# Every product on 64 rows of TensorE, in pairs that run on both halves of the array

## The chip, the cores and the metric

The kernel runs on one core of one Trainium2 chip. The metric is the time of one execution on the device, in microseconds (us). Before the change the median of three runs was 2407.49 us (2407.31 to 2407.69).

## The reference

x is 4 x 4096 x 192 in float32. Three stages follow each other. First a causal convolution over the sequence with 7 taps: the 192 channels belong to 8 heads of 24, and each head has its own taps, a softmax of 7 weights. Then two feed-forward layers with 192 channels outside and 2048 hidden values inside, over all 16384 tokens:

```
x = conv(x, softmax(weight))                    # 16384 x 192
h = x @ w_in_1;  x = (h - tanh(h)) @ w_out_1    # 192 -> 2048 -> 192
h = max(x @ w_in_2, 0);  y = (h * h) @ w_out_2  # 192 -> 2048 -> 192
```

## The kernel before

**Tiles and precision.** The tokens are cut into 32 tiles of 512. Channels and hidden values lie on partitions, tokens along the free axis. A 128-row block of hidden values is a block, there are 16 of them, and two make a step, so each layer has 8 steps per tile. Each number is split into a rounded part (hi) and the rest of it (lo), both in float32r, and a product is the sum hi*hi + lo*hi + hi*lo.

**Into the hidden layer** (`into_hidden`, lines 290 to 305). For a block, four products on all 128 rows (lines 276 to 279: 128 channels in three products, and 64 channels on the lower half together with their low part on the upper half, `a_rest`) and one product on 64 rows (line 287, `a_twin`). Each call does two steps: the whole products of the first, then four 64-row products (two blocks of the first step, then two of the second; of each two one sits on rows 0 to 63 and one on rows 64 to 127, and they write different banks of `ph`), then the whole products of the second step. So there is one stretch of 64-row products per two steps.

**The hidden values.** `ph` is two buffers of two banks. ScalarE computes act (tanh or relu, line 424), VectorE makes g (lines 579, 581), ScalarE rounds it to g_hi (lines 435, 437), and VectorE subtracts to g_lo (line 588). Both g_hi and g_lo have 4 buffers.

**Out of the hidden layer.** Layer 1 (`out_of_hidden_1`, lines 307 to 324) takes five 128-row products of 512 columns per block, into banks 0 and 1 of `py`. Layer 2 (`out_of_hidden_2`, lines 326 to 344) is turned round: the activations are the weights, 128 tokens at a time, and w_out moves through: 384 columns for g_hi (line 340) and 192 for g_lo (line 342), eight such couples per step, in all four banks of `py`. Its result has tokens on partitions and leaves in one DMA per tile (line 205).

**Order of the work.** It is written out by hand. A round (`round_of`) has layer 1 of tile t and layer 2 of tile t-1, 16 steps; the products out of a couple of steps come after the products into the next couple. Rounds 0, 1 and 31 are written out, rounds 2 to 30 are one loop (lines 402, 560, 704). In the start-up VectorE also convolves tile 1, and GpSimd splits the weights meanwhile (lines 244 to 266). Between layers ScalarE copies `py` out with the swapped halves (`copy_mid`), VectorE adds (`sum_mid`, line 632); for the result it is `copy_res` and `sum_res` (line 640). x is loaded in squares of 32 (line 176) and turned by VectorE (line 612). The convolution is on VectorE too (line 624), in fixed slots of the round.

Of the kernel before, what the change touches and what calls it, by code (L numbers as in the profile page):

```python
# [53 lines left out]
G_BUFS = 4  # L54


def conv_ffn_ffn(nc, x, weight, w_in_1, w_out_1, w_in_2, w_out_2, out):
# [21 lines left out]

    x_rows = x.rearrange("b s d -> (b s) d")  # L80
# [5 lines left out]
    with ExitStack() as ctx:  # L86
# [3 lines left out]
        def sem(name):  # L90
# [6 lines left out]
        out_columns = [[slice(0, P), slice(P, 2 * P), slice(2 * P, 2 * P + REST), slice(2 * P + REST, 2 * channels)],  # L97
                       [slice(0, P), slice(channels, channels + P), slice(P, channels),
                        slice(channels + P, 2 * channels)]]
# [26 lines left out]
        mid, mid_swap = raw_in[:, 1], raw_in[:, 0, 0]  # L126
        res_low, y_out = raw_out[:, 0], raw_out[:, 1]
# [26 lines left out]
        mid_copied = sem("mid_copied")  # L154
# [3 lines left out]
        res_copied = sem("res_copied")  # L158
        res_ready = sem("res_ready")
        y_stored = sem("y_stored")  # L160

        h_ready = sem("h_ready")
# [5 lines left out]
        N_COPIED, N_CONV, N_X = 4, 2 * (taps - 1), 2 * (P // SQUARE) * DMA  # L168

# [9 lines left out]
        def _(sp):  # L179
# [42 lines left out]
            sp.wait_ge(y_stored, DMA * tiles)  # L222
# [3 lines left out]
        def _(pool):  # L226
# [17 lines left out]
            for n in range(2 * quarters):  # L244
# [3 lines left out]
                hi_main, lo_main, hi_rest, lo_rest = out_columns[layer]  # L248
# [21 lines left out]
        def _(pe):  # L270
            def whole_products(layer, j, ops, first):
                hi, lo, rest, w = a_hi[ops], a_lo[ops], a_rest[ops], win[layer]
                for b in range(PER_STEP):
                    dst = ph[:, j % 2, b]
                    f = slice((PER_STEP * j + b) * P, (PER_STEP * j + b + 1) * P)
                    nc.tensor.matmul(dst, w[:, 0, f], hi[:], start=first, stop=False)  # L276
                    nc.tensor.matmul(dst, w[:, 1, f], hi[:], start=False, stop=False)  # L277
                    nc.tensor.matmul(dst, w[:, 0, f], lo[:], start=False, stop=False)  # L278
                    mm = nc.tensor.matmul(dst, w[:, 2, f], rest[:], start=False, stop=not first)  # L279
                return mm  # L280
# [135 lines left out]
        def _(sc):  # L416
# [92 lines left out]
            def round_of(t, base):  # L509
                peeled = isinstance(t, int)  # L510
                for k in range(2 * steps):
# [7 lines left out]
                    elif k == 0:  # L519
                        round_mid(t - 1)  # L520
# [214 lines left out]
```

## Time and profile before

| what | us |
|---|---|
| median of 3 runs | 2407.49 |
| the profiled execution, its own time | 2408.09 |
| its span, first to last instruction | 2406.1 |
| TensorE, products (PE) | 2363.9 busy, 98% |
| TensorE, weight loads (PEld) | 1896.7 busy, 79% |
| VectorE (DVE) | 1670.3 busy, 69% |
| ScalarE (ACT) | 1287.4 busy, 54% |
| GpSimd (POOL) | 66.8 busy, 3% |

Busy time is the time in which at least one instruction of the engine is under way. Products overlap in their pipeline, so the mean duration of one (about 396 ns for 512 columns) is longer than the distance from one to the next; the distance is read from the starts in the timeline. The mean granted clock of TensorE was 0.997 of full speed.

### The profile page before, as it was taken

What the parts mean: (1) busy time and instruction counts of PE and PEld (TensorE: products, weight loads), DVE (VectorE), ACT (ScalarE), POOL (GpSimd) and SP (SyncE); (2) the same over time, 40 slices, a digit from 0 to 9 for tenths busy, and PEclk for the clock granted to TensorE, in tenths of its full rate; (3) what the DMA queues carried; (4) which work ended last, traced back from release to release, by engine and by line L of the source; (5) the groups of instructions that cost most, each with busy time, mean ns of one, the idle gap of its engine ahead of it and who ended that gap; (6) DMA issues with size and microseconds to landing.
All of it is one profiled execution on the core that took longest, in us unless ns stands there. A gap on an engine that the chain in (4) does not pass through costs nothing.

```text
span 2406.1 us, 31568 instructions
## 1 busy us (share of the span) xinstructions
PE 2363.9 (98%) x11780; PEld 1896.7 (79%) x11780; DVE 1670.3 (69%) x1702; ACT 1287.4 (54%) x1544; POOL 66.8 (3%) x55
## 2 busy tenths in 40 slices
PE   4999999999999999999999999999999999999999
PEld 3688878888778888788887788887888877888878
DVE  7776766676766767676767667676767676676755
ACT  3555555555555555555555555555555555555554
POOL 8200000000000000000000000000000000000000
PEclk9999999999999999999999999999999999999999
DMA  6000000000000000000000000000000000000000
GB/s 143 15 16 1 15 15 15 15 1 15 15 15 15 15 0 15 15 15 15 0 15 15 15 15 15 0 15 15 15 15 0 15 15 15 15 15 4 3 7 14
DMA packets 158754, 36.95 MB, mean 15 GB/s; under 512 B 136209, under 2 KB 156689, under 8 KB 158737
## 3 DMA queue, kind: packets, MB, share of 16 engines
q1 hardware_dynamic: 156624, 36.46, 7.1%
q10 hardware_dynamic: 2112, 0.26, 0.1%
q8 instruction: 11, 0.18, 0.0%
q14 instruction: 7, 0.05, 0.0%
HBM read 24.12 MB, written 12.58 MB: 15 GB/s over the span
## 4 chain that ended last, share of the span: by engine, by line
PE 97%; DVE 2%; ACT 0%; issue 0%; DMA 0%; SPq 0%; DVEq 0%
PE py L340 17%; PE ph L276 12%; PE ph L278 10%; PE ph L277 10%; PE ph L279 10%; PE py L342 7%; PE ph L287 7%; PE py L322 5%; PE py L321 5%; PE py L323 5%; PE py L319 5%; PE py L320 5%; DVE conv L624 1%; DVE g_lo L588 1%; DVE g L579 0%
## 5 line engine op out<-in xcount | busy, mean ns | idle before, releaser
L424 ACT ACTIVATE act<-ph 128x1024 f32<-128x1024 f32 x512 | 524.1, 1024 | 653.4 <-PE ph L287 632.8
L588 DVE TENSOR_TENSOR g_lo<-g,g_hi 128x1024 fp32r<-128x1024 f32 x512 | 633.4, 1237 | 158.1 <-ACT g_hi L418 135.4
L340 PE MATMUL py<-wout,g_hi 128*128 128x384 f32 x2048 | 589.5, 357 | 0.0
L342 PE MATMUL py<-wout,g_lo 128*128 128x192 f32 x2048 | 511.7, 250 | 0.0
L581 DVE SCALAR_TENSOR_TENSOR g<-ph,act 128x1024 f32<-128x1024 f32 x256 | 312.9, 1222 | 256.2 <-ACT act L424 256.2
L579 DVE TENSOR_TENSOR g<-ph,act 128x1024 f32<-128x1024 f32 x256 | 312.7, 1222 | 218.2 <-ACT act L424 216.1
L276 PE MATMUL ph<-a_hi,win 128*128 128x512 f32 x1024 | 436.2, 426 | 27.8 <-DVE a_rest L600 27.8
L418 ACT ACTIVATE g_hi<-g 128x1024 fp32r<-128x1024 f32 x256 | 271.8, 1062 | 255.1 <-DVE g L579 253.3
L278 PE MATMUL ph<-a_lo,win 128*128 128x512 f32 x1024 | 406.5, 397 | 0.0
L279 PE MATMUL ph<-a_rest,win 128*128 128x512 f32 x1024 | 406.4, 397 | 0.0
L277 PE MATMUL ph<-a_hi,win 128*128 128x512 f32 x1024 | 406.3, 397 | 0.0
L342 PEld LDWEIGHTS py<-wout,g_lo 128*128 128x128 f32 x2048 | 390.7, 191 | 5.8
L340 PEld LDWEIGHTS py<-wout,g_hi 128*128 128x128 f32 x2048 | 384.6, 188 | 5.7
L276 PEld LDWEIGHTS ph<-a_hi,win 128*128 128x128 f32 x1024 | 193.1, 189 | 150.4 <-issue 121.2
L624 DVE SCALAR_TENSOR_TENSOR conv<-x_turn,taps_of,conv 128x512 f32<-128x512 f32 x384 | 283.6, 780 | 0.5 <-ACT conv L446 0.2
L437 ACT ACTIVATE g_hi<-act 128x1024 fp32r<-128x1024 f32 x256 | 271.9, 1062 | 7.2
L279 PEld LDWEIGHTS ph<-a_rest,win 128*128 128x128 f32 x1024 | 193.4, 189 | 46.6
L278 PEld LDWEIGHTS ph<-a_lo,win 128*128 128x128 f32 x1024 | 193.3, 189 | 45.6
L277 PEld LDWEIGHTS ph<-a_hi,win 128*128 128x128 f32 x1024 | 194.5, 190 | 29.3
L319 PE MATMUL py<-g_hi,wout 128*128 128x512 f32 x512 | 203.0, 396 | 0.0
L320 PE MATMUL py<-g_hi,wout 128*128 128x512 f32 x512 | 202.8, 396 | 0.0
L321 PE MATMUL py<-g_hi,wout 128*128 128x512 f32 x512 | 202.6, 396 | 0.0
(53 smaller groups left out, 1685.8 us busy)
## 6 DMA issues: line engine op xcount, KB each, us to landing
x_squares<-in_x SPq DMA_DIRECT2D x252, 64.0 KB, 2.2
out_y<-raw_out SPq DMA_DIRECT2D x32, 384.0 KB, 2.7
raw_out<-in_moe_w_out SPq DMA_DIRECT2D x8, 384.0 KB, 4.3
raw_in<-in_moe_w_in SPq DMA_DIRECT2D x8, 256.0 KB, 3.4
raw_in<-in_moe_w_in SPq DMA_DIRECT2D x16, 128.0 KB, 4.0
x_squares<-in_x ACTq DMA_DIRECT2D x4, 64.0 KB, 2.8
taps_raw<-in_weight SPq DMA_DIRECT2D x1, 0.2 KB
```

Of the source, the lines that this page charges most:

```text
L276: nc.tensor.matmul(dst, w[:, 0, f], hi[:], start=first, stop=False)
L277: nc.tensor.matmul(dst, w[:, 1, f], hi[:], start=False, stop=False)
L278: nc.tensor.matmul(dst, w[:, 0, f], lo[:], start=False, stop=False)
L279: mm = nc.tensor.matmul(dst, w[:, 2, f], rest[:], start=False, stop=not first)
L319: nc.tensor.matmul(py[:, 0], w[:, f, 0:P], hi, start=first, stop=False)
L320: nc.tensor.matmul(py[:, 0], w[:, f, P:2 * P], hi, start=False, stop=False)
L321: nc.tensor.matmul(py[:, 1], w[:, f, 2 * P:2 * channels], hi, start=first, stop=False)
L340: nc.tensor.matmul(py[:, c, 0:2 * channels], g_hi[:, j % G_BUFS, toks], wout[1][:, f, :], start=f == 0, stop=False)
L342: mm = nc.tensor.matmul(py[:, c, 0:channels], g_lo[:, j % G_BUFS, toks], wout[1][:, f, 0:channels], start=False, stop=f == blocks - 1)
L424: nc.scalar.activation(act[:, j % 2], src, ACT.Relu if layer else ACT.Tanh).then_inc(act_ready, 1)
L581: ins = nc.vector.scalar_tensor_tensor(out=g[:, j % 2], in0=src, scalar=0.0, in1=act[:, j % 2], op0=ALU.max, op1=ALU.mult)
L588: nc.vector.tensor_tensor(g_lo[:, j % G_BUFS], g[:, j % 2], g_hi[:, j % G_BUFS].bitcast(F32), ALU.subtract).then_inc(g_lo_ready, 1)
```

## The change

All products of both layers are on 64 rows, issued as pairs: one on rows 0 to 63 (`low`), one on rows 64 to 127 (`high`), into different banks.

Into the hidden layer, block 0 and block 1 of a step cross over: in `into_hidden_a` the five pieces of block 0 run on the low half and those of block 1 on the high half, in `into_hidden_b` the other four 64-row pieces of each run on the other half. Between the two parts stand the products out of the step three before (LAG = 3). Out of the hidden layer both layers have one form: six pairs for the first 128 channels into banks 0 and 1 of `py`, four pairs for the rest and its low part into banks 2 and 3. Each half has its own sum, so ScalarE copies banks 0 and 2 out (`copy_out`), VectorE adds banks 1 and 3 (`sum_out`), and then the halves of the second group are added across (`swap_mid` and `sum_mid`, `swap_res` and `sum_res`). TensorE waits for `out_summed` before it starts the next sum in `py`. The result of layer 2 has channels on partitions now; VectorE turns it in squares of 32 (`turn_y`), and it leaves in six DMAs per tile. The diff, with lines of it left out; most of what it removes is in the functions above:

```diff
+LAG = 3
...
+    def end_1(t):
+        return 1 if isinstance(t, int) and t == 0 else 2 * t
+    def end_2(t):
+        if isinstance(t, int) and t == last:
+            return 2 * last + 2
+        return 2 * t + 3
...
-        mid, mid_swap = raw_in[:, 1], raw_in[:, 0, 0]
-        res_low, y_out = raw_out[:, 0], raw_out[:, 1]
+        mid = sb("mid", [P, 2, TILE])
+        res, y_squares = raw_in[:, 0], raw_in[:, 1]
+        swaps = raw_out.rearrange("p a c d -> p (a c d)")
+        mid_swap, res_swap = swaps[:, 0:TILE], swaps[0:REST, TILE:2 * TILE]
...
             def store_y(t):
-                sp.wait_ge(res_ready, 2 * (t + 1))
-                rows = out[bass.ds(t * TILE, TILE), :].rearrange("(c p) d -> p c d", p=P)
-                sp.dma_start(rows, y_out).then_inc(y_stored, DMA)
+                for k in range(channels // SQUARE):
+                    if k % (P // SQUARE) == 0:
+                        sp.wait_ge(y_turned, 2 * t + 1 + k // (P // SQUARE))
+                    part, row = divmod(k * SQUARE, P)
+                    rows = out[bass.ds(t * TILE, TILE), k * SQUARE:(k + 1) * SQUARE]
+                    src = y_squares[row:row + SQUARE, part].rearrange("p (s d) -> p s d", d=SQUARE)
+                    sp.dma_start(rows.rearrange("(s p) d -> p s d", p=SQUARE), src).then_inc(y_stored, DMA)
...
+            def pieces(ops):
+                return ((0, a_hi[ops]), (1, a_hi[ops]), (0, a_lo[ops]), (2, a_rest[ops]), (3, a_twin[ops]))
+            def columns(j, b):
+                return slice((PER_STEP * j + b) * P, (PER_STEP * j + b + 1) * P)
+            def into_hidden_a(layer, j, n, split=None, tile=None, ops=None, first_use=False):
                 if not (isinstance(n, int) and n < 2):
                     pe.wait_ge(g_ready, n - 1)
                 if first_use:
                     pe.wait_ge(weights_ready, 3 * (layer * quarters + j // q_steps) + 1)
                 if split is not None:
                     pe.wait_ge(split, 2 * tile + 2)
+                w = win[layer]
+                for i, (part, moving) in enumerate(pieces(layer if ops is None else ops)):
+                    mm_0 = nc.tensor.matmul(ph[:, j % 2, 0], w[low, part, columns(j, 0)], moving[low, :],
+                                            start=i == 0, stop=False)
+                    mm_1 = nc.tensor.matmul(ph[:, j % 2, 1], w[high, part, columns(j, 1)], moving[high, :],
+                                            start=i == 0, stop=False)
+                mm_0.then_inc(h_half, 1)
+                mm_1.then_inc(h_half, 1)
+            def into_hidden_b(layer, j, n, ops=None):
+                pe.wait_ge(h_half, 2 * n + 2)
+                w = win[layer]
+                for i, (part, moving) in enumerate(pieces(layer if ops is None else ops)[:4]):
+                    mm_1 = nc.tensor.matmul(ph[:, j % 2, 1], w[low, part, columns(j, 1)], moving[low, :],
+                                            start=False, stop=i == 3)
+                    mm_0 = nc.tensor.matmul(ph[:, j % 2, 0], w[high, part, columns(j, 0)], moving[high, :],
+                                            start=False, stop=i == 3)
+                mm_1.then_inc(h_ready, 1)
+                mm_0.then_inc(h_ready, 1)
...
+            def out_of_hidden(layer, j, n, before=None, first_use=False):
                 if first_use and j % q_steps == 0:
+                    q = quarters - 1 if layer and j == 4 else j // q_steps
+                    pe.wait_ge(weights_ready, 3 * (layer * quarters + q + 1))
                 pe.wait_ge(g_lo_ready, n + 1)
+                w, s = wout[layer], j % G_BUFS
+                first, final = j == 0, j == steps - 1
+                if before is not None:
+                    pe.wait_ge(out_summed, 2 * before - 1)
+                for i, (b, col, g_part) in enumerate(((0, 0, g_hi), (0, P, g_hi), (1, 0, g_hi), (1, P, g_hi),
+                                                      (0, 0, g_lo), (1, 0, g_lo))):
+                    f, toks = PER_STEP * j + b, slice(b * TILE, (b + 1) * TILE)
+                    mm_0 = nc.tensor.matmul(py[:, 0], w[low, f, col:col + P], g_part[low, s, toks],
+                                            start=first and i == 0, stop=final and i == 5)
+                    mm_1 = nc.tensor.matmul(py[:, 1], w[high, f, col:col + P], g_part[high, s, toks],
+                                            start=first and i == 0, stop=final and i == 5)
+                if final:
+                    mm_0.then_inc(out_main, 1)
+                    mm_1.then_inc(out_main, 1)
+                if before is not None:
+                    pe.wait_ge(out_summed, 2 * before)
+                for i, (b, g_part) in enumerate(((0, g_hi), (1, g_hi), (0, g_lo), (1, g_lo))):
+                    f, toks = PER_STEP * j + b, slice(b * TILE, (b + 1) * TILE)
+                    mm_0 = nc.tensor.matmul(py[:, 2], w[low, f, 2 * P:2 * channels], g_part[low, s, toks],
+                                            start=first and i == 0, stop=final and i == 3)
+                    mm_1 = nc.tensor.matmul(py[:, 3], w[high, f, 2 * P:2 * channels], g_part[high, s, toks],
+                                            start=first and i == 0, stop=final and i == 3)
+                mm_0.then_inc(g_used, 1)
+                mm_1.then_inc(g_used, 1)
...
+                for k in range(2 * steps):
+                    layer, j, n = k // steps, k % steps, base + k
+                    split, tile = ((in_split, t), (mid_split, t - 1))[layer] if j == 0 else (None, None)
+                    into_hidden_a(layer, j, n, split, tile, first_use=peeled and t == layer)
+                    if k < LAG:
+                        out_of_hidden(0 if peeled and t == 1 else 1, steps - LAG + k, n - LAG,
+                                      first_use=peeled and t == 1)
+                    elif k < steps + LAG:
+                        out_of_hidden(0, k - LAG, n - LAG, before=2 * t - 1 if k == LAG else None)
                     else:
+                        out_of_hidden(1, k - LAG - steps, n - LAG, before=end_1(t) if k == LAG + steps else None,
+                                      first_use=peeled and t == 1)
+                    into_hidden_b(layer, j, n)
...
+            for k in range(steps):
+                split, tile = (in_split, 0) if k == 0 else (None, None)
+                into_hidden_a(0, k, k, split, tile, first_use=True)
+                if k >= LAG:
+                    out_of_hidden(0, k - LAG, k - LAG, first_use=True)
+                into_hidden_b(0, k, k)
...
+            for k in range(steps + LAG):
+                n = step_2(last) + k
                 if k < steps:
+                    split, tile = (mid_split, last) if k == 0 else (None, None)
+                    into_hidden_a(1, k, n, split, tile, ops=0)
+                if k < LAG:
+                    out_of_hidden(1, steps - LAG + k, n - LAG)
+                else:
+                    out_of_hidden(1, k - LAG, n - LAG, before=end_2(last - 1) if k == LAG else None)
+                if k < steps:
+                    into_hidden_b(1, k, n, ops=0)
...
+            def copy_out(end, steps_done, dst):
+                sc.wait_ge(out_main, 2 * end)
+                copy(dst[:, 0], py[:, 0], out_copied)
+                sc.wait_ge(g_used, 2 * steps_done)
+                copy(dst[:, 1], py[:, 2], out_copied)
             def copy_mid(t):
                 if not (isinstance(t, int) and t == 0):
                     sc.wait_ge(mid_split, 2 * t)
+                copy_out(end_1(t), step_1(t) + steps, mid)
+            def swap_mid(t):
+                sc.wait_ge(out_summed, 2 * end_1(t))
                 if isinstance(t, int) and t == 0:
                     sc.wait_ge(weights_ready, 3 * 2 * quarters)
+                copy(mid_swap[low, :], mid[high, 1], mid_swapped)
+                copy(mid_swap[high, :], mid[low, 1], mid_swapped)
...
+                copy_out(end_2(t), step_2(t) + steps, res)
+            def swap_res(t):
+                sc.wait_ge(out_summed, 2 * end_2(t))
+                copy(res_swap[:], res[high, 1], res_swapped)
...
+                    else:
+                        if k == 0:
+                            round_mid(t - 1)
+                        if k == 2:
+                            swap_res(t - 2)
                     if k == 5 and not (peeled and t == last):
                         copy_x(t + 1)
+                    if k == 10:
+                        swap_mid(t)
                     if k == 13:
                         if peeled and t == last:
                             round_mid(t, ops=0)
                         else:
                             round_in(t + 1)
                     round_g(layer, j, base + k)
+                    if k == LAG - 2:
+                        if peeled and t == 1:
+                            copy_mid(0)
+                        else:
+                            copy_res(t - 2)
+                    if k == steps + LAG - 2:
                         copy_mid(t)
...
+            def sum_out(end, dst):
+                for part in range(2):
+                    ve.wait_ge(out_copied, 2 * end - 1 + part)
+                    nc.vector.tensor_tensor(dst[:, part], py[:, 2 * part + 1], dst[:, part],
+                                            ALU.add).then_inc(out_summed, 1)
             def sum_mid(t):
+                ve.wait_ge(mid_swapped, 2 * t + 2)
+                nc.vector.tensor_tensor(mid[:, 1], mid[:, 1], mid_swap[:], ALU.add).then_inc(mid_ready, 1)
             def sum_res(t):
+                ve.wait_ge(res_swapped, t + 1)
+                nc.vector.tensor_tensor(res[low, 1], res[low, 1], res_swap[:], ALU.add).then_inc(res_ready, 1)
+            def turn_y(t, part):
+                if part == 0:
+                    if not (isinstance(t, int) and t == 0):
+                        ve.wait_ge(y_stored, N_Y * t)
+                    ve.wait_ge(out_summed, 2 * end_2(t) - 1)
+                else:
+                    ve.wait_ge(res_ready, t + 1)
+                rows = low if part else slice(0, P)
+                nc.vector.transpose(y_squares[rows, part], res[rows, part]).then_inc(y_turned, 1)
...
+                        if k == LAG - 2:
+                            sum_out(end_1(0), mid)
+                        if k == 3:
                             sum_mid(0)
+                    else:
+                        if k == LAG - 2:
+                            sum_out(end_2(t - 2), res)
+                        if k == 2:
+                            sum_res(t - 2)
                         if k == 4:
+                            turn_y(t - 2, 0)
+                            turn_y(t - 2, 1)
                     if k == 3 and not (peeled and t == last):
                         turn_x(t + 1, 0)
                         turn_x(t + 1, 1)
+                    if k == 5:
+                        low_operands(1, mid, mid_rounded, mid_split, t - 1)
                     if k in conv_slots and not (peeled and t == last):
                         i = 2 * conv_slots.index(k)
                         conv_steps(t + 1, range(i, i + 2))
+                    if k == steps + LAG - 2:
+                        sum_out(end_1(t), mid)
+                    if k == (11 if peeled and t == last else 13):
+                        sum_mid(t)
                     if k == 14:
                         if peeled and t == last:
                             low_operands(0, mid, mid_rounded, mid_split, t)
                         else:
                             low_operands(0, conv, in_rounded, in_split, t + 1)
                     low_g(j, base + k)
...
+            sum_out(end_2(last), res)
+            turn_y(last, 0)
             sum_res(last)
+            turn_y(last, 1)
```

## Rows read from the trace of the kernel before

**Rows 1.** The page, busy time of each engine (share of the span), xinstructions:
```profile
PE 2363.9 (98%) x11780; PEld 1896.7 (79%) x11780; DVE 1670.3 (69%) x1702; ACT 1287.4 (54%) x1544; POOL 66.8 (3%) x55
```
**Rows 2.** The page, the chain that ended last, by engine:
```profile
PE 97%; DVE 2%; ACT 0%; issue 0%; DMA 0%; SPq 0%; DVEq 0%
```
**Rows 3.** Timeline, start of the dense stretch and end (start us, us, engine, line):
```profile
77.17 0.76 PE L276 MATMUL ph<-a_hi,win 128*128 128x512 f32 x1 [4.64 <-DVE a_rest L600]
...
2401.12 0.25 PE L342 MATMUL py<-wout,g_lo 128*128 128x192 f32 x1
2401.41 0.88 ACT L418 ACTIVATE raw_out<-py 128x384 f32<-128x384 f32 x2 [6.96 <-PE py L342]
2403.05 0.37 SPq L205 DMA_DIRECT2D out_y<-raw_out  x1
```
**Rows 4.** Timeline of TensorE products around one stretch of 64-row products:
```profile
1000.97 0.39 PE L279 MATMUL ph<-a_rest,win 128*128 128x512 f32 x1
1001.29 0.73 PE L287 MATMUL ph<-a_twin,win 64*128 64x512 f32 x4
...
1002.28 0.40 PE L277 MATMUL ph<-a_hi,win 128*128 128x512 f32 x1
...
1005.78 0.39 PE L322 MATMUL py<-g_lo,wout 128*128 128x512 f32 x1
```
**Rows 5.** The same stretch in narrower windows, its first two products, its weight loads:
```profile
1001.29 0.50 PE L287 MATMUL ph<-a_twin,win 64*128 64x512 f32 x2
...
1001.29 0.30 PEld L287 LDWEIGHTS ph<-a_twin,win 64*128 64x128 f32 x4 [0.36 <-issue]
...
1001.40 0.19 PEld L287 LDWEIGHTS ph<-a_twin,win 64*128 64x128 f32 x2
```
**Rows 6.** Timeline of TensorE, first product of 16 couples (layer 2), and the next:
```profile
1031.45 0.34 PE L340 MATMUL py<-wout,g_hi 128*128 128x384 f32 x1
...
1035.99 0.42 PE L276 MATMUL ph<-a_hi,win 128*128 128x512 f32 x1
```
**Rows 7.** Windows, one round: busy us (xinstructions) by engine, granted clock, DMA:
```profile
1000.00:1073.60 73.60, 73.60 (x369) 59.08 (x368) 51.41 (x54) 40.09 (x48) 0.00 (x0) 1.00 0.06 12
```
**Rows 8.** First weight load of line 276; line 296's own view (first and last start):
```profile
29.32 0.29 PEld L276 LDWEIGHTS ph<-a_hi,win 128*128 128x128 f32 x1 [23.21 <-issue]
...
L296 PEldq EVENT_SEMAPHORE  x6: 51/51/51, 30.4 to 141.6; - x6
```
**Rows 9.** Groups of VectorE and ScalarE by form (busy us, mean ns | idle before):
```profile
L588 DVE TENSOR_TENSOR g_lo<-g,g_hi 128x1024 fp32r<-128x1024 f32 x512 | 633.4, 1237 | 158.1 <-ACT g_hi L418 135.4 <-ACT g_hi L437 16.4
L579 DVE TENSOR_TENSOR g<-ph,act 128x1024 f32<-128x1024 f32 x256 | 312.7, 1222 | 218.2 <-ACT act L424 216.1
L612 DVE STREAM_TRANSPOSE x_turn<-x_squares 128x512 f32<-128x512 f32 x64 | 41.6, 687 | 1.7 <-DMA x_squares<-in_x 1.7
L632 DVE TENSOR_TENSOR raw_in<-py,raw_in 128x512 f32<-128x512 f32 x32 | 22.1, 692 | 39.2 <-ACT raw_in L418 39.2
...
L424 ACT ACTIVATE act<-ph 128x1024 f32<-128x1024 f32 x512 | 524.1, 1024 | 653.4 <-PE ph L287 632.8 <-PE ph L279 20.7
L418 ACT ACTIVATE g_hi<-g 128x1024 fp32r<-128x1024 f32 x256 | 271.8, 1062 | 255.1 <-DVE g L579 253.3
L418 ACT ACTIVATE raw_in<-py 64x512 f32<-64x512 f32 x64 | 38.0, 594 | 84.9 <-PE py L323 84.2
L418 ACT ACTIVATE raw_in<-py 128x512 f32<-128x512 f32 x32 | 19.2, 601 | 0.8
```
**Rows 10.** DMA queues and issues: packets, MB, share; KB each, us to landing:
```profile
q8 instruction: 11, 0.18, 0.0%
...
x_squares<-in_x SPq DMA_DIRECT2D x252, 64.0 KB, 2.2
out_y<-raw_out SPq DMA_DIRECT2D x32, 384.0 KB, 2.7
```
**Rows 11.** DMA queues in the window from 235 to 2300 us, the whole list:
```profile
q1 hardware_dynamic: 129360, 25.57, 6.0%
```

More of the change, by code:

```diff
@@ L157, in conv_ffn_ffn @@
         mid_split = sem("mid_split")
-        res_copied = sem("res_copied")
+        res_swapped = sem("res_swapped")
         res_ready = sem("res_ready")
+        y_turned = sem("y_turned")
         y_stored = sem("y_stored")
+        h_half = sem("h_half")
         h_ready = sem("h_ready")
@@ L221, in _ @@
                 store_y(t)
-            sp.wait_ge(y_stored, DMA * tiles)
+            sp.wait_ge(y_stored, N_Y * tiles)
         @block.gpsimd
@@ L270, in _ @@
         def _(pe):
[L271 to L280, printed above, removed]
-            def half_products(layer, j, ops, first):
-                twin, w = a_twin[ops], win[layer]
-                for b in range(PER_STEP):
-                    f = slice((PER_STEP * j + b) * P, (PER_STEP * j + b + 1) * P)
-                    rows = slice(REST * b, REST * (b + 1))
-                    mm = nc.tensor.matmul(ph[:, j % 2, b], w[rows, 3, f], twin[rows, :], start=first, stop=not first)
-                return mm
-            def into_hidden(layer, j, n, split=None, tile=None, ops=None, first_use=False):
+            def pieces(ops):
[3 more added lines that the diff above has]
+            def into_hidden_a(layer, j, n, split=None, tile=None, ops=None, first_use=False):
                 if not (isinstance(n, int) and n < 2):
@@ L296, in into_hidden @@
                     pe.wait_ge(weights_ready, 3 * (layer * quarters + j // q_steps) + 1)
-                ops = layer if ops is None else ops
                 if split is not None:
                     pe.wait_ge(split, 2 * tile + 2)
-                whole_products(layer, j, ops, True)
-                half_products(layer, j, ops, False).then_inc(h_ready, 1)
-                if not (isinstance(n, int) and n < 2):
-                    pe.wait_ge(g_ready, n)
-                half_products(layer, j + 1, ops, True)
@@ L496, in copy_res @@
             def copy_res(t):
-                sc.wait_ge(g_used, step_2(t) + steps)
-                if not (isinstance(t, int) and t == 0):
-                    sc.wait_ge(res_ready, 2 * t)
-                for c in (0, 2):
-                    copy(res_low[:, c:c + 2, :], py[:, c:c + 2, channels:2 * channels], res_copied)
+                copy_out(end_2(t), step_2(t) + steps, res)
+            def swap_res(t):
+                sc.wait_ge(out_summed, 2 * end_2(t))
+                copy(res_swap[:], res[high, 1], res_swapped)
             def first_weights(q):
@@ L565, in _ @@
                 nonlinear(1, j, n)
-                if j == 1:
+                if j == 2:
+                    swap_res(last - 1)
+                round_g(1, j, n)
+                if j == LAG - 2:
                     copy_res(last - 1)
-                round_g(1, j, n)
             copy_res(last)
+            swap_res(last)
         @block.vector
```

134 lines of the change are left out of this document (20 added, 114 removed).

## Prediction

> **What bounds the kernel now.** I read the page's list of engines first: TensorE's products are busy 98% of the span [rows 1]. Then the chain that ended last: TensorE has 97% of it, VectorE 2% [rows 2]. So time goes where TensorE's sequence gets shorter or longer, and nowhere else while that holds. Next, where it is dense: it waits 4.64 us for VectorE's split of tile 1 until 77.17 us, and ends with the product at 2401.12 [rows 3]; a round in the middle has 73.60 us busy of 73.60, at a granted clock of 1.00, that is 2.4 GHz [rows 7]. Ahead of 77.17 VectorE's start-up sets the time, and the diff leaves its order alone. So the sum is made over 77.17 to 2401.4, with what lies behind it.
>
> Then the distances between products, from starts in the timeline:
> - A 128-row product of 512 columns: from 1002.28 to 1005.78 lie 15 of them, 3.50 us, 0.2333 us each [rows 4].
> - 64-row products: four take 0.73 us, the first two of them 0.50 [rows 4, 5]. Had they run one after the other, the second of the first two would end 0.23 later than the first; instead two end at +0.50 and all four at +0.73. So two on different halves run together, and the second pair costs 0.23. All four weight loads together take 0.30 us [rows 5], so those of a pair load together too.
> - The change between the forms: from the start of line 279 at 1000.97 to that of line 277 at 1002.28 are 1.31 us [rows 4]. Two pairs (2 x 0.231) and two whole products (2 x 0.2333) explain 0.929. The other 0.381 us is lost at entry and exit, where the array takes nothing new; the weight loads too wait 0.36 us there [rows 5].
> - Layer 2 outward: 16 couples of 384 and 192 columns from 1031.45 to 1035.99, 0.2838 us a couple [rows 6]. 576 columns at the rate above would be 0.262: short products wait for their weights.
>
> **The change part by part.** How many pairs are left at 77.17? Before: 504 of 512 steps into the hidden layer, 250 steps out of layer 1, 256 out of layer 2. After: LAG is 3 and the start-up still waits for the same split, so 504 steps in and 507 out (five done instead of six). A step in was 8 whole products and one pair, now 5 + 4 = 9 pairs. A step out of layer 1 was 10 whole products, now 6 + 4 = 10 pairs. Out of layer 2 it was 8 couples, now 10 pairs. After: 504 x 9 + 507 x 10 = 9606 pairs.
>
> What a pair costs in an unbroken row of pairs no row shows. From below 0.226, as the rounding of 0.73 - 0.50 allows; from above 0.2345, slightly over the whole product's 0.2333, which moves the same 512 columns. I take 0.231, nearer to the only pair that stands behind another.
>
> The terms:
> 1. Changes of form go: 504 / 2 = 252 stretches x 0.381 = -96.0 us. This is the gain.
> 2. Whole products become pairs: 504 x 8 + 250 x 10 = 6532, x (0.2333 - 0.231) = -15.0 us.
> 3. One more step out is left at 77.17: 10 x 0.231 = +2.3 us.
> 4. Layer 2 outward: 256 x (10 x 0.231 - 8 x 0.2838) = 256 x 0.040 = +10.1 us. More columns (5120 for 4608 a step), yet nearly the same time, as the wait for weights goes.
> 5. Tail. Before, from the last product's end at 2401.37 to the span's end at 2406.1 are 4.7 us [rows 3]. After: copy 0.60, add 0.69, swap 0.59, add 0.69, turn 0.69 [rows 9], with 0.05 between, 3.5 us; two issues (0.37 the one before) and about 2.7 to landing, between 2.2 for 64 KB and more for squares written [rows 10]: 7.2 in all, +2.5 us. The first turn and four of six DMAs lie beside the swap.
>
> Sum: -96.1 us. Against the profiled execution's own 2408.1 that is 2312.0; the median stands 0.6 lower: 2311.4.
>
> What costs nothing because TensorE covers it:
> - The wait for `h_half`. Part b crosses over on banks that part a wrote; between them stand ten pairs, 2.3 us, so a is long done. Only in the first three steps nothing stands between, some 0.4 us each (the form change's price), ahead of 77.17, under VectorE's start-up.
> - The hand-over of `py`, the tightest place. Times from the end T of step 1's products in, a step being 19 pairs, 4.39 us. ScalarE: act 1.02, then waiting for g, g_hi until T+3.5; its copy of bank 0 until T+4.1 (the product is ready at T+2.6), bank 2 until T+4.6. VectorE has waited since T+2.3; it adds until T+4.8 and T+5.35 [rows 9]. TensorE wants bank 0 at 4.39 + 1.16 = T+5.55 and bank 2 at T+6.9. Margin 0.75 us. Queued behind VectorE's wait are low_g of step 1 (done T+6.6, wanted two steps later) and g of step 2, T+7.8, which frees `ph` for step 4, wanted at T+8.8. Behind ScalarE's copies, act of step 2 starts 0.2 late. In layer 2, ScalarE squares without waiting for g, so that hand-over has more room.
> - VectorE's load. Per round four adds, one add across for each layer and two turns are at most 4.8 us on top of 51.41 [rows 7, 9], in 70.3 us. ScalarE's 40.09 grows by less. If VectorE's slack of some 14 us a round were gone, each further us would cost 31.
> - Stores: 6 issues of 64 KB for one of 384 KB. SP waits for `y_turned` of step 4, behind load_x, which waits for step 3; the next wait of VectorE on `y_stored` is a round later, against 2.7 us to landing.
> - LAG: GpSimd has split the weights by then; the outward products need g_lo of three steps back, ready 4.7 us after T and wanted 9.9 after.
>
> **Rivals.**
> (a) Instructions are handed over too slowly. Slower side. A pair is four instructions, so 0.231 us allows 58 ns each, all the time. The densest long stretch before is layer 2's: 64 in 4.54 us, 71 ns each [rows 6]. Were that a limit and not the weights, a pair would take 0.284: 9606 x 0.053 = +509, 2820 us. It decides against the change from 0.0101 more a pair, 60 ns an instruction. Against it: line 296's wait, which comes 40 instructions after the first load of line 276 at 29.32, is at the sequencer at 30.4, 27 ns each [rows 8]. For it: that is a burst into an empty queue. The Trainium skill, page "TensorE: Matmul & The Clock Gate", section "Wait — 56ns, not 53.3ns?", says that with hardware decoding off the sequencer spends about 62 ns per matmul; if the loads cost the same, an estimate by that page is 0.248 a pair and 2475 us. The burst of 27 ns says that it isn't so here.
> (b) The hand-over of `py` is late by some 0.5 us, twice in each of 31 rounds: +31, 2342 us. For it: the margin above is thin and built of five steps. Against: each duration is a mean of many rows.
> (c) The loop's code outgrows what stays at hand. Its body goes from 368 products with loads (736 instructions) to 608 (1216). Before, no instruction packet moves between 235 and 2300 us [rows 11], though 11 of 16 KB moved on one queue in all [rows 10]: the body stays. If it no longer did, one landing of 2.2 us a pass, uncovered, would cost 29 x 2.2 = 64, 2375 us. The Trainium skill, "Runtime: NRT & Kernel Launch", "Instruction fetch mechanics", warns that a taken branch out of a window of two blocks of 256 instructions stalls; 736 were beyond that window already, and the round shows no stall [rows 7]. The same section gives TensorE 2048 instructions, which 1216 fit.
> (d) The change doesn't do what it says: in an unbroken row the halves don't load together. Two loads, 0.19 each [rows 5], are 0.38 a pair: 9606 x 0.149 = +1431, 3742 us. Against it: four loads in 0.30 us [rows 5].
>
> **Chances.** The forecast 0.76; (a) 0.06; (b) 0.10; (c) 0.05; (d) 0.03. The likeliest one's own range is 9606 pairs at 0.226 to 0.2345: 2263 to 2345, which takes in (b). So 2262 to 2345. Faster by over 0.2% (about what a measurement of this kernel can tell from no change) are the forecast, (b) and (c), less 0.01 for the narrow case between: 0.90; slower (a) and (d), 0.09; within 0.2% 0.01.
>
> **What would show it.** After: no idle time of the weight loads put down to issue in every second step; pairs of one line spaced 0.23 apart over whole steps; a round of 70 us with TensorE busy throughout; "PE" idle on `out_summed` absent (else b); a round's first product late (c); pairs at 0.24 or more (a). The forecast is wrong if the pair's distance is outside 0.226 to 0.2345, or TensorE isn't the chain any more.

## The result and the profile after

The changed kernel takes 2329.62 us (median of 4 runs, 2328.95 to 2331.01), against 2407.57 of the kernel before, run beside it: ratio 0.9677, 95% interval 0.966 to 0.9694. Forecast were 2311.4 us and a range of 2262 to 2345. The direction and the main mechanism came true; of the 96 us forecast, 78 came.

The page after: engines, then the chain that ended last by engine (they answer to [rows 1, 2]):

```profile
PE 2279.3 (98%) x19460; PEld 2080.8 (89%) x19460; DVE 1786.6 (77%) x1862; ACT 1341.7 (58%) x1608; POOL 65.9 (3%) x55
...
PE 97%; DVE 2%; SPq 0%; DMA 0%; ACT 0%; issue 0%; DVEq 0%
```

TensorE has the chain as before, with 1.65 times as many products. About a round in the middle, as in [rows 7], and then most of the loop (busy us and instructions of PE, PEld, DVE, ACT, POOL; clock, DMA share, GB/s), both without a gap in the products:

```profile
1000.00:1070.60 70.60, 70.60 (x608) 64.65 (x607) 54.72 (x58) 41.64 (x50) 0.00 (x0) 1.00 0.08 13
300.00:2170.00 1870.00, 1870.00 (x16032) 1713.02 (x16031) 1450.94 (x1529) 1101.59 (x1320) 0.00 (x0) 1.00 0.08 13
```

In the long window 8016 pairs take 1870 us, 0.2333 each. A round is 304 pairs, so it takes 70.9 us (73.6 for the older round). VectorE went from 51.41 to 54.72 us in about a round, ScalarE from 40.09 to 41.64. The timeline of products, to be set against [rows 4]:

```profile
1000.02 0.39 PE L354 MATMUL py<-g_hi,wout 64*128 64x512 f32 x1
1000.05 0.39 PE L356 MATMUL py<-g_hi,wout 64*128 64x512 f32 x1
...
1000.96 0.39 PE L322 MATMUL ph<-a_hi,win 64*128 64x512 f32 x1
...
1001.89 0.39 PE L309 MATMUL ph<-a_hi,win 64*128 64x512 f32 x1
...
1003.06 0.39 PE L343 MATMUL py<-g_hi,wout 64*128 64x512 f32 x1
...
1004.92 0.39 PE L354 MATMUL py<-g_lo,wout 64*128 64x512 f32 x1
```

The second of a pair starts 0.03 us after the first. From 1000.02 to 1004.92 are 21 pairs through all four lines, 4.90 us: 0.2333 each, and no border between two groups is longer than the rest. The loss at a change of form is gone, and the pair costs just what a whole product did. Start and end of the dense stretch, to be set against [rows 3]:

```profile
77.36 0.76 PE L309 MATMUL ph<-a_hi,win 64*128 64x512 f32 x1 [7.12 <-DVE a_rest L615]
...
2320.95 0.39 PE L356 MATMUL py<-g_lo,wout 64*128 64x512 f32 x1
...
2321.39 0.60 ACT L415 ACTIVATE raw_in<-py 128x512 f32<-128x512 f32 x1 [0.34 <-PE py L356]
2323.35 3.01 SPq L226 DMA_DIRECT2D out_y<-raw_in  x6
2324.12 0.70 DVE L668 STREAM_TRANSPOSE raw_in<-raw_in 64x512 f32<-64x512 f32 x1
```

TensorE still waits for VectorE's split of tile 1, until nearly the same time (77.17 before). The tail from the last product's end at 2321.34 to the span's end at 2328.2 is 6.9 us.

### The profile page after: what moved, and what is told of

Same layout as the page of the kernel before. It is cut to its first block, busy times and chain, and to the rows that moved or that the text cites. A ratio compares the mean times of both kernels' runs of the same rounds, so it can differ in the third digit from the quotient of the medians.

```text
span 2328.2 us, 48142 instructions
## 1 busy us (share of the span) xinstructions
PE 2279.3 (98%) x19460; PEld 2080.8 (89%) x19460; DVE 1786.6 (77%) x1862; ACT 1341.7 (58%) x1608; POOL 65.9 (3%) x55
## 4 chain that ended last, share of the span: by engine, by line
PE 97%; DVE 2%; SPq 0%; DMA 0%; ACT 0%; issue 0%; DVEq 0%
PE py L343 27%; PE ph L309 22%; PE py L354 18%; PE ph L322 18%; PE py L345 4%; PE ph L311 3%; PE py L356 3%; PE ph L324 3%; DVE conv L639 1%; DVE g_lo L603 1%; SPq L193 0%; DVE g L594 0%; DMA x_squares<-in_x 0%; DVE a_rest L615 0%; ACT g_hi L415 0%
## 5 line engine op out<-in xcount | busy, mean ns | idle before, releaser
L345 PE MATMUL py<-g_hi,wout 64*128 64x512 f32 x2048 | 561.0, 393 | 0.0
L343 PE MATMUL py<-g_hi,wout 64*128 64x512 f32 x2048 | 560.2, 392 | 0.0
L343 PEld LDWEIGHTS py<-g_hi,wout 64*128 64x128 f32 x2048 | 376.0, 184 | 40.8
L345 PEld LDWEIGHTS py<-g_hi,wout 64*128 64x128 f32 x2048 | 380.0, 186 | 0.2
L309 PE MATMUL ph<-a_hi,win 64*128 64x512 f32 x1024 | 321.5, 393 | 36.6 <-DVE a_rest L615 30.6
L311 PE MATMUL ph<-a_hi,win 64*128 64x512 f32 x1024 | 322.3, 394 | 0.0
L324 PE MATMUL ph<-a_hi,win 64*128 64x512 f32 x1024 | 321.2, 393 | 0.0
L345 PE MATMUL py<-g_lo,wout 64*128 64x512 f32 x1024 | 321.1, 393 | 0.0
L322 PE MATMUL ph<-a_hi,win 64*128 64x512 f32 x1024 | 320.5, 392 | 0.2
L356 PE MATMUL py<-g_hi,wout 64*128 64x512 f32 x1024 | 320.6, 393 | 0.0
L356 PE MATMUL py<-g_lo,wout 64*128 64x512 f32 x1024 | 320.4, 392 | 0.0
L343 PE MATMUL py<-g_lo,wout 64*128 64x512 f32 x1024 | 320.4, 392 | 0.0
L354 PE MATMUL py<-g_hi,wout 64*128 64x512 f32 x1024 | 319.8, 391 | 0.0
L354 PE MATMUL py<-g_lo,wout 64*128 64x512 f32 x1024 | 319.7, 391 | 0.0
L309 PEld LDWEIGHTS ph<-a_hi,win 64*128 64x128 f32 x1024 | 187.6, 184 | 59.0 <-issue 31.1
```

The lines of the kernel that those rows point to most:

```text
L309: mm_0 = nc.tensor.matmul(ph[:, j % 2, 0], w[low, part, columns(j, 0)], moving[low, :], start=i == 0, stop=False)
L311: mm_1 = nc.tensor.matmul(ph[:, j % 2, 1], w[high, part, columns(j, 1)], moving[high, :], start=i == 0, stop=False)
L322: mm_1 = nc.tensor.matmul(ph[:, j % 2, 1], w[low, part, columns(j, 1)], moving[low, :], start=False, stop=i == 3)
L324: mm_0 = nc.tensor.matmul(ph[:, j % 2, 0], w[high, part, columns(j, 0)], moving[high, :], start=False, stop=i == 3)
L343: mm_0 = nc.tensor.matmul(py[:, 0], w[low, f, col:col + P], g_part[low, s, toks], start=first and i == 0, stop=final and i == 5)
L345: mm_1 = nc.tensor.matmul(py[:, 1], w[high, f, col:col + P], g_part[high, s, toks], start=first and i == 0, stop=final and i == 5)
```

## The experiments

All are variants of the changed kernel but e2, which varies the kernel before. Those that leave out a part of the work (e4, e5, e6, e9, e10) don't compute the result any more. Of the kernels with fewer columns (e5, e6, e9, e10), run once each, only the distances between products are used.

**e1: products out of the hidden layer back on 128 rows.**

```diff
-                    mm_0 = nc.tensor.matmul(py[:, 0], w[low, f, col:col + P], g_part[low, s, toks], ...)
-                    mm_1 = nc.tensor.matmul(py[:, 1], w[high, f, col:col + P], g_part[high, s, toks], ...)
+                    for i, (col, g_part) in enumerate(((0, g_hi), (P, g_hi), (0, g_lo))):
+                        mm = nc.tensor.matmul(py[:, b], w[:, f, col:col + P], g_part[:, s, toks], ...)
```

`b` is the block; the second group does likewise, into banks 2 and 3.

> The changed kernel with the products out of the hidden layer back on 128 rows (block 0 into banks 0 and 2 of py, block 1 into banks 1 and 3, the same sum and the same 10 distances a step); into the hidden layer stays in 64-row pairs. Theory: the gain of the change is the stretches of another form that are gone, 0.38 us each for entry and exit; here one such stretch comes back per step, twice as many as in the kernel before: 504 x 0.381 = +192 on 2329.6, 2522 us. Rival: the gain comes from the new order (LAG of three, products out between the two parts into the hidden layer), and the form costs little: within 10 us of 2330.

Measured: 2521.1 us, +191.5 on the changed kernel, 0.380 a stretch. The timeline shows where, the entry into the 64-row form and the exit from it:

```profile
1001.42 0.39 PE L354 MATMUL py<-g_lo,wout 128*128 128x512 f32 x1
1001.74 0.50 PE L322 MATMUL ph<-a_hi,win 64*128 64x512 f32 x1
...
1002.08 0.39 PE L322 MATMUL ph<-a_hi,win 64*128 64x512 f32 x1
...
1003.71 0.39 PE L309 MATMUL ph<-a_twin,win 64*128 64x512 f32 x1
...
1004.03 0.73 PE L343 MATMUL py<-g_hi,wout 128*128 128x512 f32 x2
1004.60 0.39 PE L343 MATMUL py<-g_lo,wout 128*128 128x512 f32 x1
```

Entry: from 1001.42 to 1002.08 are two distances, 0.66 us where 0.467 would do: 0.19 lost. Exit: from 1003.71 to 1004.60 are three, 0.89 where 0.70 would do: 0.19 lost. The order with LAG is the same as in the changed kernel, so the rival, that the new order is the gain, falls: with pairs into the hidden layer only, the kernel is 4.8% slower than the kernel before (ratio 1.0476, 1.0446 to 1.0506).

**e2: the kernel before without its 64-row products.**

```diff
-                for b in range(PER_STEP):
+                for b in range(1):
                     f = slice((PER_STEP * j + b) * P, (PER_STEP * j + b + 1) * P)
-                    rows = slice(REST * b, REST * (b + 1))
-                    mm = nc.tensor.matmul(ph[:, j % 2, b], w[rows, 3, f], twin[rows, :], start=first, stop=not first)
+                    mm = nc.tensor.matmul(ph[:, j % 2, b], w[:, 3, f], twin[:, :], start=first, stop=not first)
```

(Lines left out: block 1's `start` and `stop` flags move to its whole products.)

> The kernel before with each two 64-row products of line 287 replaced by one product on all 128 rows for block 0 alone, so block 1 lacks its part and block 0 gets a wrong one; as many distances of 0.233 us, no stretch of another form. Theory: 252 stretches lose 0.843 us each and get two whole products at 0.2333 for it, 0.376 less: -95, 2312.5 us. Rival: the loss at a stretch is only time that would be waited anyway (for g), and other waits take its place: 2400 or more.

Measured: 2309.2 us, 97.8 less than before beside it (ratio 0.9596, 0.9568 to 0.9623), 0.388 a stretch where 0.376 was expected; the 3 us between them are within the interval. Its timeline goes on at one pace through line 286, where [rows 4] has the gap:

```profile
1013.36 0.39 PE L279 MATMUL ph<-a_rest,win 128*128 128x512 f32 x1
1013.60 0.63 PE L286 MATMUL ph<-a_twin,win 128*128 128x512 f32 x2
1014.06 0.39 PE L276 MATMUL ph<-a_hi,win 128*128 128x512 f32 x1
```

So the loss at the stretches sat on the path with its full size, and nothing took its place.

**e3: part b right behind part a.**

```diff
                     into_hidden_a(layer, j, n, split, tile, first_use=peeled and t == layer)
+                    into_hidden_b(layer, j, n)
                     ...
-                    into_hidden_b(layer, j, n)
```

> The changed kernel with the second part into the hidden layer (crossed over) right behind the first in every round, products out after both. Nothing stands between a bank's products from the one half and from the other, so the wait for h_half is open. In the changed kernel's first steps, where this is so, the pair behind the wait is late by 0.36 us (from 35.34 to 36.17 us three starts, 0.83 for 2 x 0.233). Theory: 504 x 0.36 = +181, 2511 us. Rival: a half whose own products are done goes on at once and the other catches up, so that under 0.1 us a step is lost: 2330 to 2380.

Measured: 2504.3 us, +174.6. The edit is in the rounds alone, 31 of 16 steps: 496 steps and not the 504 expected, so 0.352 a step. The pair behind the wait:

```profile
1003.68 0.39 PE L309 MATMUL ph<-a_twin,win 64*128 64x512 f32 x1
...
1004.16 0.49 PE L322 MATMUL ph<-a_hi,win 64*128 64x512 f32 x1
...
1004.50 0.39 PE L322 MATMUL ph<-a_hi,win 64*128 64x512 f32 x1
```

0.82 us from 1003.68 to 1004.50 for two distances of 0.233: 0.35 lost. The ten pairs that the changed kernel puts there hide this wait; without them the change would have cost 4% instead of bringing 3%.

**e4: one half only.**

```diff
-                    mm_1 = nc.tensor.matmul(ph[:, j % 2, 1], w[high, part, columns(j, 1)], moving[high, :], ...)
+                    if i in (0, 4):
+                        mm_1 = nc.tensor.matmul(ph[:, j % 2, 1], w[high, part, columns(j, 1)], moving[high, :], ...)
```

In the three other groups too only the first and the last product of the upper half stay.

> The changed kernel without the products on the upper half, but for the first and the last of each group; the work of the rest of that half is left out. Theory: the two products of a pair run wholly side by side and the distance of 0.2335 us is that of one product of 512 columns, so pairs without a partner are spaced the same: 2330 us within 10. Rival: part of the 20 ns over 512 / 2.4 GHz comes from the partner (two loads or two hand-overs in a row): distances of 0.22 or less where no partner stands, at least 11 x 512 x 0.013 = 73 us less, 2257 or below.

Measured: 2331.0 us, the same as the changed kernel's 2329.6. Products of one half without a partner, and their pace:

```profile
1000.88 0.39 PE L357 MATMUL py<-g_hi,wout 64*128 64x512 f32 x1
...
1001.12 0.40 PE L357 MATMUL py<-g_hi,wout 64*128 64x512 f32 x1
...
1001.35 0.63 PE L357 MATMUL py<-g_lo,wout 64*128 64x512 f32 x2
```

0.235 from one to the next. The partner adds nothing that shows here; the two halves run side by side.

**e5 and e6: 384 and 256 of the 512 columns**, in all products but the first of each sum.

```diff
+                    c = N if i else TILE
-                    mm_0 = nc.tensor.matmul(ph[:, j % 2, 0], w[low, part, columns(j, 0)], moving[low, :], ...)
+                    mm_0 = nc.tensor.matmul(ph[:, j % 2, 0, 0:c], w[low, part, columns(j, 0)], moving[low, 0:c], ...)
```

> The changed kernel with 384 of the 512 columns in every product but the first of each sum; the rest of the tokens lack those parts. Only the distance between pairs counts. Theory: distance = columns / 2.4 GHz + 20 ns, the same 20 ns that stand in 0.2333 (213 + 20) for 128 rows and, twice, in the couples of layer 2 before (576 / 2.4 = 240 + 2 x 20 = 280 against 284 measured): 160 + 20 = 180 ns. Rival: the chain of weight loads sets it (a load is issued with the product before it, takes 183 ns, and the next product starts some 47 ns after its end): 233 ns whatever the columns.

> As the kernel with 384 columns, with 256. Theory of a fixed hand-over: 107 + 20 = 127 ns, unless a floor shows; a pair is four instructions, so 127 ns would be 32 ns each, above the 27 ns of the burst at the start of the kernel before. Rival, instructions handed over at 50 to 60 ns each: 200 to 240 ns. Rival, loads: 233 ns, or a floor near 140 ns, which is half of a couple of layer 2 before (0.284 for two loads).

Timeline of the kernel with 384 columns, the first and last of six pairs:

```profile
1001.51 0.33 PE L311 MATMUL ph<-a_hi,win 64*128 64x384 f32 x1
...
1002.38 0.33 PE L346 MATMUL py<-g_hi,wout 64*128 64x384 f32 x1
```

Timeline of the kernel with 256 columns, the first and last of 14 pairs:

```profile
1001.84 0.28 PE L311 MATMUL ph<-a_hi,win 64*128 64x256 f32 x1
...
1003.37 0.28 PE L358 MATMUL py<-g_lo,wout 64*128 64x256 f32 x1
```

0.87 / 5 = 174 ns and 1.53 / 13 = 118 ns. Neither theory gets this: a fixed hand-over of 20 ns would give 180 and 127, the loads 233 twice. Per column it is 0.456 ns at 512 (233.3), 0.453 at 384 and 0.460 at 256: nearly all of the distance grows with the columns, and between 256 and 512 a column adds (233.3 - 118) / 256 = 0.45 ns, with 2 to 3 ns besides. At the granted 2.4 GHz a clock is 0.417 ns, so what I had called a hand-over is mostly a slower column. Why, these runs don't tell; no operand of another type was tried. Four instructions in 118 ns are 29 ns each, so handing them over has room to spare. Whole times were 1938.6 and 1902.1 us; VectorE is busy 90% and 92% of these spans, and TensorE no longer has most of the chain.

**e7: short weights.**

```diff
-                for i, (b, g_part) in enumerate(((0, g_hi), (1, g_hi), (0, g_lo), (1, g_lo))):
+                for i, (b, g_part) in enumerate(((0, g_hi), (0, g_lo), (1, g_lo), (1, g_hi))):
+                    m = REST if i in (1, 2) else P
-                    mm_0 = nc.tensor.matmul(py[:, 2], w[low, f, 2 * P:2 * channels], g_part[low, s, toks], ...)
+                    mm_0 = nc.tensor.matmul(py[0:m, 2], w[low, f, 2 * P:2 * P + m], g_part[low, s, toks], ...)
```

`mm_1` has the same edit. The order of the four pairs changes too, so that the two short ones stand between two others.

> The changed kernel with 64 instead of 128 columns of weights in the four g_lo products of the last group (the product of two low parts is left out, some 1e-7 of the result). 2 of 19 pairs a step have half the load. Theory (the columns streamed and a fixed hand-over set the distance): no change within those pairs, and 2330 us, unless 64 columns of weights count as another form; then one stretch a step at 0.38 us, +192, 2522. Rival (loads set it): those pairs at 0.18, 504 x 2 x 0.05 = 50 us less, 2280.

Measured: 2330.3 us, no change. A weight load of 64 columns takes 0.13 us in place of 0.18, and the product behind it comes no sooner (timeline of loads, then of products):

```profile
1001.19 0.18 PEld L355 LDWEIGHTS py<-g_hi,wout 64*128 64x128 f32 x1
...
1001.42 0.13 PEld L355 LDWEIGHTS py<-g_lo,wout 64*64 64x64 f32 x1
...
1001.65 0.39 PE L355 MATMUL py<-g_lo,wout 64*64 64x512 f32 x1
...
1001.88 0.39 PE L355 MATMUL py<-g_lo,wout 64*64 64x512 f32 x1
...
1002.12 0.39 PE L355 MATMUL py<-g_hi,wout 64*128 64x512 f32 x1
```

Fewer weight columns in the 64-row form are no change of form that costs, either.

**e8: layer 2 turned round again, in pairs.** The products out of layer 2 in this kernel (copies, adds and the store are those before the change, and `sum_out` serves layer 1 alone):

```diff
+                def group(c_low, c_high, start, stop):
+                    for b in range(PER_STEP):
+                        f = PER_STEP * j + b
+                        for g_part, cols in ((g_hi, 2 * channels), (g_lo, channels)):
+                            for half, c in ((low, c_low), (high, c_high)):
+                                toks = slice(b * TILE + c * P, b * TILE + (c + 1) * P)
+                                mm = nc.tensor.matmul(py[:, c, 0:cols], g_part[half, s, toks], w[half, f, 0:cols], ...)
+                # groups (0, 1), (2, 3), wait for the first, (1, 0), wait for the second, (3, 2)
```

> The changed kernel with layer 2's products out turned round as in the kernel before (activations as weights, w_out moving, 384 and 192 columns, tokens on partitions, one DMA a tile), but in 64-row pairs that cross over: banks 0 | 1, 2 | 3, then 1 | 0, 3 | 2, so no sum per half is needed and the copies, adds and turns of the result go back to those before. 4608 columns a step instead of 5120. Theory: a couple in pairs costs what one on 128 rows does, 0.284: 256 x (10 x 0.2335 - 8 x 0.284) = -16 us, and the tail is 2.5 shorter: 2311 us. Rival: the short pairs are late (192 columns leave 80 ns for four instructions and two loads), or the cross-over wait after 0.57 us is open by some 0.1 us twice a step: 2330 to 2380.

Measured: 2314.5 us (2312.8 to 2316.3), ratio to before 0.9617 (0.9601 to 0.9633), and this interval doesn't meet that of the changed kernel's ratio: faster than the changed kernel by 15 us, 0.6%. A step out of layer 2 in its timeline:

```profile
1000.42 0.36 PE L373 MATMUL py<-wout,g_hi 64*128 64x384 f32 x2
1000.59 0.27 PE L373 MATMUL py<-wout,g_lo 64*128 64x192 f32 x2
...
1002.67 0.42 PE L320 MATMUL ph<-a_hi,win 64*128 64x512 f32 x1
```

Eight couples in 2.25 us, 0.281 each, near the 0.284 on 128 rows [rows 6], and against 2.33 for the changed kernel's ten pairs. The wait of the cross-over behind four pairs doesn't show in this step. At 0.456 ns a column 576 columns would take 0.263; the other 0.02 of a couple is what the next two kernels ask about.

**e9 and e10: 192 and 128 columns**, the diff of e5 with another N.

> As the kernels with 384 and 256 columns, with 192: what sets the couple of 384 and 192 columns at 0.281 us, where 0.456 ns a column gives 0.263? Theory of a floor: a short product waits for its weights, and 0.281 less the 0.174 of 384 columns leaves 107 ns: pairs of 192 columns are 107 ns apart. Rival: no floor, the columns alone count, 192 x 0.45 + 2 = 88 ns, and the couple's rest has another cause.

> The same with 128 columns. Floor: 107 ns again, as with 192. Rival without a floor: 128 x 0.45 + 2 = 60 ns, or, if handing over four instructions at 27 to 29 ns each is the limit, 108 to 116 in both kernels.

Timeline of the kernel with 192 columns, the first and last of 17 pairs:

```profile
999.89 0.27 PE L311 MATMUL ph<-a_lo,win 64*128 64x192 f32 x1
...
1001.67 0.27 PE L324 MATMUL ph<-a_rest,win 64*128 64x192 f32 x1
```

1.78 / 16 = 111 ns, close to the floor's 107 and far from 88: there is a floor, and 174 + 111 = 285 ns is the couple of layer 2 (281 to 284). What makes the floor, the weights or the handing over of four instructions, this stretch doesn't separate, and the kernel with 128 columns was to. But it ran at another pace, its products first, then its loads:

```profile
1000.69 0.41 PE L346 MATMUL py<-g_hi,wout 64*128 64x128 f32 x1
...
1002.82 0.41 PE L324 MATMUL ph<-a_hi,win 64*128 64x128 f32 x1
...
1000.58 0.33 PEld L346 LDWEIGHTS py<-g_hi,wout 64*128 64x128 f32 x1
```

Ten pairs in 2.13 us are 213 ns each, and a load takes 0.33 us for 0.18 elsewhere; the whole kernel takes 2267.6 us, longer than with 192 columns (1921.0). All is about twice as slow as elsewhere, as in the other kernels' first products after 29 us. The durations fit the lower level, 1.2 GHz, from end to end. The page of this run has no row of the granted clock, where all others have one. The windows view prints 1.00 for it, but it prints 1.00 as well for the first products of the kernel with 192 columns, whose pace is just as slow (the window, then the products in it):

```profile
28.00:35.00 7.00, 5.37 (x38) 4.65 (x40) 3.90 (x4) 1.34 (x2) 6.84 (x7) 1.00 0.68 134
...
30.20 0.41 PE L311 MATMUL ph<-a_lo,win 64*128 64x192 f32 x1
...
30.63 0.41 PE L311 MATMUL ph<-a_twin,win 64*128 64x192 f32 x1
```

From 30.20 to 30.63 are two distances, some 215 ns each. So at the slow pace pairs of 192 and of 128 columns stand equally far apart, and about twice as far as the 111 ns: the floor doesn't depend on the columns, and it grows as TensorE's pace falls. That speaks against the handing over of instructions. Four in 213 ns are 53 ns each, while the burst of [rows 8], where a load took 0.29 us and so the pace was slow too, had one every 27 ns. The weights are what is left of the two, but no run has fewer weight columns in such short pairs, so that they make the floor isn't shown.

## Why the prediction was right, and where it was off

- **What bounds.** Right: TensorE is the chain before and after, 97% each.
- **Term 1, changes of form, -96.0.** Right in place and size: e1 gives 0.380 a stretch, e2 0.388 (forecast 0.381, from one stretch of [rows 4]; with the pair at 0.2333 the same rows give 0.377, 1 us less in all).
- **Term 2, whole products become pairs, -15.0.** Wrong: this is the step that failed. I took 0.231 for a pair, from 0.73 - 0.50 in [rows 4, 5], one distance between two rounded numbers behind a late start; the rounding alone allows 0.22 to 0.24, wider than the 0.226 that I gave as its lower end. In an unbroken row it is 0.2333, that of the whole product. The term is nil: 15 us of the miss. The row of 15 whole products was the better witness, since the columns alone set the distance (e4, e5, e6).
- **Term 3, one more step, +2.3.** The order is as read; its size follows the pair.
- **Term 4, layer 2 outward, +10.1.** The pairs were off by the same 0.0023: 256 x (2.333 - 2.270) = +16.1, 6 us of the miss. That short products wait for their weights, which I gave as the reason for the couple's 0.2838, isn't shown: there is a floor (e9), and its cause is open. e8 turns layer 2 round again and takes 15 us less (forecast 18.5, of which 2.5 for the tail).
- **Term 5, tail, 7.2 us.** Measured 6.9. Its parts as written add up to 6.9 and not 7.2, and that they meet the measured time is luck: two of them were off in opposite ways. The six DMA issues take 3.01 us, 0.50 each and not 0.37, so they end 1.5 us behind the last turn and not 0.74; the landing takes 1.8 and not 2.7.
- With terms 2 and 4 put right the sum gives 2311.4 + 15.0 + 6.0 = 2332.4; measured are 2329.6, and the difference is within the interval (some 4 us on either side). Most of it is a term left out, 3.4 us. In the kernel before, the first distance of 512 columns behind a row of couples is longer by 0.027, 0.26 from the 1035.99 of [rows 6] to the next product; that came once in two steps of layer 2, some 128 times:

```profile
1036.25 0.40 PE L277 MATMUL ph<-a_hi,win 128*128 128x512 f32 x1
```

- With this and the 1 us of term 1 the sum is 2330.0.
- **What costs nothing.** The wait for `h_half`: hidden as said, and worth 0.352 us a step where it is open (e3; said 0.4). VectorE rose by 3.3 us in the windows, at most 4.8 said.
- **Rival (b), the hand-over of `py`.** It didn't come: in the list of waits the products never wait for `out_summed`. The margin can be read at the result of layer 2, first VectorE's two adds, then TensorE's next product into bank 0:

```profile
1014.96 1.29 DVE L648 TENSOR_TENSOR raw_in<-py,raw_in 128x512 f32<-128x512 f32 x2 [1.69 <-ACT raw_in L415]
...
1016.36 0.39 PE L343 MATMUL py<-g_hi,wout 64*128 64x512 f32 x1
```

- The first add takes 0.69, so bank 0 is free at 1015.65, 0.7 us ahead (0.75 said).
- **Rival (a), handing over instructions.** Refuted with numbers by e6: 29 ns each, twice as fast as needed. The Trainium skill's 62 ns per matmul with hardware decoding off ("TensorE: Matmul & The Clock Gate", "Wait — 56ns, not 53.3ns?") gave the prediction an estimate of 248 ns a pair with the loads at the same price; the trace has 118. Even for the two matmuls alone an estimate by that page is 124 ns, above the 118 of e6 and the 111 of e9, so that price isn't paid in these runs.
- **Rival (c), the loop's code.** The loop runs to about 2208 us, an estimate from its 29 rounds of 70.93. The DMA queues between 300 and 2170 us in the changed kernel list no instruction packet:

```profile
q1 hardware_dynamic: 195360, 24.27, 7.9%
```

- so a loop body of 1216 instructions stays at hand too, as the 2048 of the Trainium skill's "Runtime: NRT & Kernel Launch", "Instruction fetch mechanics", would have it. The stall at a taken branch out of two blocks, of which the same section warns, doesn't show: TensorE is busy 1870.00 of 1870.00 us over 26 rounds.
- **Rival (d), the halves don't run together.** Refuted by the changed kernel's pairs, 0.2333 us apart, and by e4: without partners the same time.

## What to carry to other kernels

A few 64-row products among 128-row ones can take nearly twice their time: here 0.38 us lost on top of 0.47 for two pairs, to be read only from the starts around it, and a kernel that keeps to either form is free of it; pairs in half of the kernel are worse than hardly any (e1). Pairs on the two halves were as fast as whole products where each wrote its own bank (two halves into one bank at once was not run), had 512 columns, and other work stood between a bank's two halves. For the price of an operation in a long row, measure a long row: one distance taken from two rounded ends was off by 1%, and with it the forecast gain by a fifth (21 of 96 us).

## What the runs showed of the hardware that I had not expected

A column costs 0.45 ns at a granted clock of 1.00, in 64-row pairs of 256, 384 and 512 columns alike (118, 174, 233 ns), not the 0.417 of 2.4 GHz. At 192 columns a floor of about 111 ns has taken over; an estimate from these numbers puts the crossing near 240 columns ((111 - 3) / 0.45). At half the pace the floor is 213 to 215, for 192 and 128 columns alike. Loads overlap each other as well: in the kernel with 256 columns those of one half start 0.12 us apart and take 0.18 each (timeline of weight loads):

```profile
1002.08 0.18 PEld L311 LDWEIGHTS ph<-a_twin,win 64*128 64x128 f32 x1
...
1002.20 0.19 PEld L346 LDWEIGHTS py<-g_hi,wout 64*128 64x128 f32 x1
...
1002.32 0.18 PEld L346 LDWEIGHTS py<-g_hi,wout 64*128 64x128 f32 x1
```

And the kernel with 128 columns in all products but the first of each sum ran at half pace from end to end, without a row of the granted clock on its page (e10, one run). A partner on the other half starts 0.01 us or less behind the first in e1 and e3 and 0.03 in the changed kernel, with no effect on the distance.
